# The order of the first tiles of a fused attention and two-MLP kernel, and the point at which its weights are loaded

**Profiler page.** One profiled execution on the slowest core, in us unless ns is written; L12 is line 12 of the kernel. 1 busy time (PEld: TensorE's weight loads), 2 busy tenths in 40 slices (PEclk: granted clock), 3 DMA queues, 4 the chain that ended last, 5 costly groups with the idle time before them and its releaser, 6 DMA issues.

```text
span 2588.3 us, 34864 instructions
## 1 busy us (share of the span) xinstructions
PE 2535.2 (98%) x11352; PEld 2121.6 (82%) x11352; DVE 2144.4 (83%) x2287; ACT 1721.7 (67%) x1980; POOL 161.6 (6%) x131
## 2 busy tenths in 40 slices
PE   6799999999999999999999999999999999999999
PEld 5588888888888888888888888888888888888887
DVE  5588888888888888888888878888888888888876
ACT  2467766676667766776667666676677667766666
POOL 3200000000000000000000000000000000000000
PEclk8899999999999999999999999999999999999999
DMA  5211133223411221123222432222112211242220
GB/s 188 59 45 45 45 60 74 45 45 52 82 45 37 45 65 37 37 42 67 38 37 37 46 64 37 37 45 65 37 37 44 65 37 37 41 68 37 33 36 10
DMA packets 208582, 129.23 MB, mean 50 GB/s; under 512 B 40352, under 2 KB 184992, under 8 KB 208544
## 3 DMA queue, kind: packets, MB, share of 16 engines
q1 hardware_dynamic: 207248, 125.20, 25.3%
q10 hardware_dynamic: 1296, 3.54, 0.3%
HBM read 42.07 MB, written 12.68 MB: 21 GB/s over the span
## 4 chain that ended last, share of the span: by engine, by line
PE 87%; SPq 4%; DMA 3%; DVE 3%; ACT 2%; issue 2%; ACTq 0%; DVEq 0%
PE sums L300 14%; PE sums L302 14%; PE sums L301 14%; PE h_bank L300 12%; PE h_bank L302 12%; PE h_bank L301 12%; SPq L219 4%; PE s_bank L300 3%; PE s_bank L301 2%; PE s_bank L302 2%; DMA pt_lo<-turned 2%; DVE pt_lo L727 1%; DVE act_hi L758 1%; DVE act_lo L751 1%; DMA probs<-kv_t 1%
## 5 line engine op out<-in xcount | busy, mean ns | idle before, releaser
L751 DVE TENSOR_TENSOR act_lo<-act_full,act_hi 128x1024 fp32r<-128x1024 f32 x768 | 1010.0, 1315 | 33.7 <-ACT act_hi L553 7.5
L758 DVE CAST act_hi<-act_full 128x1024 fp32r<-128x1024 f32 x765 | 552.8, 723 | 211.8 <-ACT act_full L574 127.4
L563 ACT ACTIVATE act_full<-h_bank 128x1024 f32<-128x1024 f32 x384 | 394.4, 1027 | 404.3 <-PE h_bank L302 365.2
L300 PE MATMUL h_bank<-in_hi,w_hi 128*128 128x512 f32 x1536 | 602.8, 392 | 7.1 <-POOL w_lo L896 4.6
L300 PE MATMUL sums<-act_hi,w_hi 128*128 128x512 f32 x1536 | 599.5, 390 | 4.5 <-DVE in_lo L779 2.4
L302 PE MATMUL sums<-act_lo,w_hi 128*128 128x512 f32 x1536 | 600.8, 391 | 0.0
L302 PE MATMUL h_bank<-in_lo,w_hi 128*128 128x512 f32 x1536 | 600.3, 391 | 0.0
L301 PE MATMUL h_bank<-in_hi,w_lo 128*128 128x512 f32 x1536 | 600.0, 391 | 0.0
L301 PE MATMUL sums<-act_hi,w_lo 128*128 128x512 f32 x1536 | 599.2, 390 | 0.0
L569 ACT ACTIVATE relu<-h_bank 128x1024 f32<-128x1024 f32 x384 | 393.0, 1023 | 155.0 <-PE h_bank L302 152.7
L574 ACT ACTIVATE act_full<-relu 128x1024 f32<-128x1024 f32 x384 | 407.5, 1061 | 10.8
(11 more groups left out here) (101 smaller groups left out, 1847.2 us busy)
## 6 DMA issues: line engine op xcount, KB each, us to landing
pt_lo<-turned SPq DMA_DIRECT2D x752, 96.0 KB
inv_b<-inv_row SPq DMA_DIRECT2D x48, 256.0 KB, 4.3
y_t<-w_raw SPq DMA_DIRECT2D x48, 256.0 KB, 4.1
q_raw<-q_t SPq DMA_DIRECT2D x47, 256.0 KB, 4.1
kv_late<-kv_t SPq DMA_DIRECT2D x12, 512.0 KB, 4.9
relu<-w_all SPq DMA_DIRECT2D x8, 256.0 KB, 5.5
probs<-kv_t SPq DMA_DIRECT2D x2, 512.0 KB, 10.5
turned<-kv_t ACTq DMA_DIRECT2D x2, 512.0 KB, 14.0
```

Of the source, the lines that this page charges most:

```text
L300: nc.tensor.matmul(out, w_parts[0], m_parts[0], start=start, stop=False)
L563: nc.scalar.activation(act_full[:, p % 2, :], h_bank[p % 2][:, :], ACT.Gelu_apprx_sigmoid)\
L751: nc.vector.tensor_tensor(act_lo[p % 4][:, :], act_full[:, p % 2, :], act_hi[p % 4][:, :].bitcast(F32), ALU.subtract).then_inc(act_split, 1)
L758: nc.vector.tensor_copy(act_hi[p % 4][:, :], act_full[:, p % 2, :]).then_inc(act_hi_done, 1)
```

**Starting point.**

| what | value |
|---|---|
| time, median of 3 runs | 2605.85 us (2605.34 to 2606.14) |
| the profiled execution, own time / span | 2590.11 us / 2588.3 us |
| mean granted TensorE clock | 0.993 |
| busy: PE, DVE, ACT, POOL | 2535.2, 2144.4, 1721.7, 161.6 us |
| chain that ended last, share of PE | 87% |
| inv_b<-inv_row, median from issue to landing | 4.3 us |
| q_raw<-q_t, median from issue to landing | 4.1 us |
| w_all chunks (256 KB each), issue to landing, medians by slot, 0 to 110 us | 3.9 to 5.5 us |

**Task.**

```python
# q: (2, 12288, 128) f32, kv: (2, 384, 32, 128) f32; w_in: (128, 2048), w_out: (2048, 128), twice
kv_pool = kv.reshape(B, H // 4, 4, W // 4, 4, C).mean(axis=(2, 4))
k = v = kv_pool.reshape(B, -1, C) @ w_sr                # 768 keys a batch
s = (q @ k.transpose(0, 2, 1)) / np.sqrt(C)
a = np.exp(s - s.max(-1, keepdims=True))
a /= a.sum(-1, keepdims=True) + 1e-09
x = a @ v
h = x @ moe_w_in
y1 = (h / (1 + np.exp(-1.702 * h))) @ moe_w_out          # the first MLP
y = np.square(np.maximum(y1 @ moe2_w_in, 0)) @ moe2_w_out # the second MLP
```

**Change tried.** The order of the first tiles is rewritten. Before, the scores of tiles 0, 1 and 2 are followed by the first half of tile 0, the first half of tile 1, the second half of tile 0. After, they are the scores of tiles 0 and 1 and one score of tile 2, then the first half of tile 0, its last down matmuls and the values of tile 1, the second half of tile 0, and the first half of tile 1; the rest of the scores of tile 2 and those of tile 3 are set between these. The scores of tile 0 go to four banks instead of two. The weights have landing places for twelve chunks instead of eight, and their loads wait for six pooled chunks instead of nine; the queries of tile 2 get a landing place of their own. The iteration t = 0 leaves the loop for straight code, and four instead of three high parts of tile 0 are made on ScalarE.

```diff
-EARLY_HI = (1, 3, 5)
+EARLY_HI = (1, 2, 4, 6)
...
-        early_bank = (1, 2, 1, 2, 1, 2, 0, 1, 2, 1, 2, 2)
-        early_free = (0, 0, 1, 2, 3, 4, 0, 5, 6, 8, 9, 11)
-        early_scores = [score_view((h_bank[0], h_bank[1], s_bank)[n]) for n in early_bank]
-        early_turned = [h_bank[0][:, 0:KEYS], sums[:, 0:KEYS]]
+        early_bank = (1, 2, 0, 3, 1, 2, 0, 1, 2, 2, 2, 2)
+        early_exp_free = {7: 5, 8: 6, 9: 9, 10: 10, 11: 11}
+        early_lo_free = {4: 1, 5: 2, 6: 3}
+        early_scores = [score_view((h_bank[0], h_bank[1], s_bank, sums)[n]) for n in early_bank]
+        early_turned = [(h_bank[0], h_bank[1], s_bank, sums)[n][:, 0:KEYS] for n in early_bank[0:SUB]]
...
-                return in_hi[0], in_lo[0]
+                return in_hi[1], in_lo[1]
...
-        w_slot = [kv_slot[n // 2][:, n % 2 * W_CHUNK:n % 2 * W_CHUNK + W_CHUNK] for n in range(8)]
+        w_place = [kv_slot[n] for n in (4, 5, 0, 1, 2, 3, 0, 1)]
+        w_slot = [w_place[n // 2][:, n % 2 * W_CHUNK:n % 2 * W_CHUNK + W_CHUNK] for n in range(W_CHUNKS)]
+        q_third = kv_slot[9][:, 0:TOK]
...
-            return 16 * t + 8 + p if not (isinstance(t, int) and t < 0) else p
+            if isinstance(t, int) and t < 1:
+                return 16 * (t + 1) + p
+            return 16 * t + 8 + p
         def second_pair(t, p):
-            return 16 * t + 16 + p if not (isinstance(t, int) and t == TILES - 1) else 16 * t + 8 + p
+            if isinstance(t, int) and t in (0, TILES - 1):
+                return 16 * t + 8 + p
+            return 16 * t + 16 + p
...
-            body(0, 0, 0)
...
+                sp.wait_ge(q_lo_done, 2 if isinstance(a, int) and a == 3 else a)
...
             def load_w(n):
-                if n < 8:
-                    sp.wait_ge(pooled_done, n // 2 + 1)
-                else:
-                    sp.wait_ge(w_lo_done, n - 7)
-                sp.dma_start(w_slot[n % 8], w_all[:, bass.ds(W_ORDER[n] * W_CHUNK, W_CHUNK)])\
-                  .then_inc(w_in[n % 8], 16)
+                sp.dma_start(w_slot[n], w_all[:, W_ORDER[n] * W_CHUNK:W_ORDER[n] * W_CHUNK + W_CHUNK])\
+                  .then_inc(w_in[n], 16)
...
             load_q(1)
-            sp.wait_ge(pooled_done, 3 * KV_CHUNKS // 4)
-            for n in range(8):
+            sp.wait_ge(pooled_done, KV_CHUNKS // 2)
+            for n in range(12):
                 load_w(n)
+            sp.wait_ge(pooled_done, 10)
+            sp.dma_start(q_third, q_t[:, 2 * TOK:3 * TOK]).then_inc(q_third_in, 16)
+            load_q(3)
             spread_inv(0)
             fetch_inv(0)
-            load_q(2)
-            for n in range(8, 13):
-                load_w(n)
-            load_q(3)
-            for n in range(13, W_CHUNKS):
+            for n in range(12, W_CHUNKS):
+                sp.wait_ge(w_lo_done, n - 7)
                 load_w(n)
             move_turned(1)
+            load_q(4)
             move_turned(2)
+            move_turned(3)
...
-                        pe.wait_ge(y2_copied, a - 2)
+                        pe.wait_ge(y2_copied, 1 if isinstance(a, int) and a == 2 else a - 2)
...
+            def pair(m, before, p, n, src, first_sum, half=None, ready=None, apart=False):
+                if apart and p == LAG - 1:
+                    for e in range(2):
+                        down(before, FF // 128 - 2 + e, n - LAG)
+                    for e in range(2):
+                        up(m, 2 * p + e, n, src)
+                    return
+                if apart and p == LAG:
+                    for e in range(2):
+                        up(m, 2 * p + e, n, src)
+                    first_sum()
+                    for e in range(2):
+                        down(m, e, n - LAG)
+                    return
...
-            early_score(0, 0)
-            early_score(0, 1)
             for j in range(SUB):
-                early_score((j + 2) // SUB, (j + 2) % SUB)
-                early_turn(j)
+                early_score(0, j)
+            early_turn(0)
+            early_turn(1)
+            early_score(1, 0)
+            early_turn(2)
+            early_score(1, 1)
+            early_turn(3)
             early_score(1, 2)
+            early_score(1, 3)
             for c in range(KC):
                 value(0, c, 0)
-            early_score(1, 3)
-            early_score(2, 0)
-            early_score(2, 1)
...
-            def early_values(p, e):
+            def next_score(a, j):
+                score(a, j, score_view(s_bank), SUB * a + j)
+            next_score(2, 0)
+            def between_up(p, e):
                 if (p, e) == (0, 0):
                     pe.wait_ge(exp_done, 2 * SUB - 1)
-                if (p, e) == (0, 2):
-                    early_score(2, 2)
-                    pe.wait_ge(exp_done, 2 * SUB + 2)
-                if (p, e) == (1, 2):
-                    early_score(2, 3)
-                if p in (5, 6):
-                    value(1, 3 * (p - 5) + e, 0)
-            first_half(-1, None, source(1), early_values, early_w(0))
+                if (p, e) == (1, 0):
+                    pe.wait_ge(exp_done, 2 * SUB)
+                if (p, e) == (4, 2):
+                    next_score(2, 1)
+            pe.wait_ge(x_lo_done, 1)
+            for p in range(PAIRS):
+                pair(0, None, p, first_pair(-1, p), source(0), lambda: None, between_up, early_w(0))
+            pe.wait_ge(w_lo_done, W_CHUNKS // 2)
+            for p in range(PAIRS - LAG, PAIRS):
+                if p == PAIRS - 1:
+                    value(1, 0, 0)
+                    value(1, 1, 0)
+                for e in range(2):
+                    down(0, 2 * p + e, first_pair(-1, p))
+            for c in range(2, KC):
+                value(1, c, 0)
+            next_score(2, 2)
+            def between_second_up(p, e):
+                if (p, e) == (3, 0):
+                    next_score(2, 3)
+                if p >= 4 and e == 1:
+                    next_score(3, p - 4)
+            pe.wait_ge(y1_lo_done, 1)
+            for p in range(PAIRS):
+                pair(1, None, p, second_pair(0, p), source(0), lambda: pe.wait_ge(x_copied, 2),
+                     between_second_up, early_w(1))
+            def between_last_up(p, e):
+                if 3 <= p <= 5 and e > 0:
+                    value(2, 2 * (p - 3) + e - 1, 0)
+            pe.wait_ge(w_lo_done, W_CHUNKS)
+            pe.wait_ge(x_lo_done, 2)
+            for p in range(PAIRS):
+                pair(0, 1, p, first_pair(0, p), source(1), lambda: None, between_last_up)
...
+            def split_third_q_hi():
+                act.wait_ge(q_third_in, 16)
+                act.wait_ge(scores_done, SUB)
+                nc.scalar.activation(q_hi[:, :], q_third, ACT.Copy).then_inc(q_hi_done, 1)
...
+                if isinstance(n, int) and n == 0:
+                    act.wait_ge(w_lo_done, 4)
...
-            split_q_hi(2)
+            split_third_q_hi()
             early_exp(1, 1)
             early_exp(1, 2)
-            split_x_hi(0, 0, 1)
             early_exp(1, 3)
-            for j in range(SUB):
-                early_exp(2, j)
-            first_half(-1, 0, None)
+            split_x_hi(0, 0, 0)
+            def next_exp(a, j):
+                exp(a, j, score_view(s_bank))
+            for p in range(PAIRS):
+                gelu(p, first_pair(-1, p))
+                if p in EARLY_HI:
+                    act_hi_too(p, first_pair(-1, p))
+                if p == 3:
+                    next_exp(2, 0)
+                if p == 6:
+                    split_pt_hi(1, 0)
+            next_exp(2, 1)
+            split_pt_hi(1, 2)
+            split_pt_hi(1, 4)
+            y1_hi(0, PAIRS - 1, PAIRS - 1, in_hi[0][:, :])
+            split_x_hi(1, 0, 1)
+            act.wait_ge(w_lo_done, W_CHUNKS)
+            for p in range(PAIRS):
+                rectify(p, second_pair(0, p), p)
+                if p == 2:
+                    next_exp(2, 3)
+                if p >= 4:
+                    next_exp(3, p - 4)
+                square(p, second_pair(0, p))
+                if p == 0:
+                    next_exp(2, 2)
+                if p == 1:
+                    split_q_hi(3)
+            for p in range(PAIRS):
+                gelu(p, first_pair(0, p))
+                if p == 2:
+                    copy_y2(0)
+                if p < 3:
+                    split_pt_hi(2, 2 * p)
+                if p == 3:
+                    split_q_hi(4)
+                if p == 6:
+                    split_x_hi(2, second_pair(0, PAIRS), 0)
...
+                    if isinstance(a, int) and a == 1:
+                        dve.wait_ge(q_lo_done, 3)
...
-            early_max(0, 0)
-            early_max(0, 1)
-            early_max(0, 2)
+            for j in range(SUB):
+                early_max(0, j)
             split_early_lo(0)
-            early_max(0, 3)
             split_early_lo(1)
             early_max(1, 0)
+            invert(0)
```

(156 more changed lines are left out.)

6 lines of the change are left out of this document (2 added, 4 removed).

**Forecast.** TensorE was taken to bound the kernel once going, so only the start could move: 10 us from an earlier first up matmul, plus 10 of later loss, minus 2 paid, 18 us less, 2588 us, range 2577 to 2600.

**Effect.** The kernel now needs 0.92% less time.

The changed kernel takes 2581.89 us (median of 4, 2580.90 to 2583.56) against 2605.99 us (2605.34 to 2607.23) before: 24.1 us less, ratio 0.9908, 95% interval 0.9890 to 0.9925.

The account below looks back on a forecast made before the run.

Parts of the forecast that it names:

- That TensorE bounds the steady tiles and only the start can move: Whole kernel: TensorE is busy 52.00 of 52 us from 118 to 170 us, so only the start can gain.
- First up matmul at 50 us, 10 us earlier: Start of the first tile's MLP: x near 48 us, first up matmul near 50 instead of 60.04 us.
- 36 + 8 + 4.3 us: Ahead of x: the reciprocals' trip through memory, 36 + 8 us and a fetch of 4.3 us, giving x near 48.
- Weight splits over near 60 us: Weight chunk splits in the start: they should end near 60 us and stop colliding with VectorE.
- The forecast's reverse case, 2614 us: Start: early weight loads delay last keys and values 3 us, second half stalls on y1 at half clock; slower, chance 0.05.
- Some 10 us of the later loss won back and 2 us paid: From 50 to 170 us, 33 us are lost; some 10 come back, 2 are paid for scores moved behind the start.
- the stall behind the third tile's query load: Before x: ScalarE stands at these queries' split, GpSimd 17.51 us; they load after the reciprocals' 7.85 us, taking 6.67 more.
- the collisions of the weight splits with VectorE: In the start: late weight splits collide with VectorE; the change should end this, with splits over near 60 us.
- the low clock: TensorE from 50 to 118 us: granted clock 0.77, against 0.97 afterwards; still low when the MLP begins.

**Why the prediction was right, and where its sum was not.**

The forecast was 2588 us, 18 us less, in a range of 2577 to 2600; measured were 24.1 us less. Point by point:

- That TensorE bounds the steady tiles and only the start can move: right. The first store of a finished tile is issued at 159.7 us instead of 183.2 (185.9 in a second profile of the old kernel), and from there to the last store both kernels take nearly the same, 2417.0 and, in the old kernel's second profile, 2414.8 us (2402.7 in its first, in which one wait that varies between executions was 10 us shorter).
- First up matmul at 50 us, 10 us earlier: nearly right, 51.84 instead of 60.04, 8.2 us. The trip of the reciprocals through memory, for which x (the attention output) waits, was put at 36 + 8 + 4.3 us; their fetch took 4.48 us, but their store 10.48, not 7.85. With the new loads in the old order it took 10.50 us, with the old loads in the new order 8.60.
- Weight splits over near 60 us: right, 59.05. The forecast's reverse case, 2614 us, did not come. Loads released after six pooled chunks do not delay the keys and values: the last pooling starts at 21.92 us instead of 21.79. Waiting for nine in the changed kernel took 2583.3 us, inside the uncertainty. Nor did y1, the first MLP's output, stall the second half or leave the clock low: TensorE is busy 9.73 of the 10 us from 80 to 90 us, where it begins, at a granted clock of 1.00.
- Some 10 us of the later loss won back and 2 us paid, so 8 us after the first up matmul: this is the term that was mis-sized. From the first up matmul to the first store the old kernel takes 123.2 us (125.0 in the second profile) and the changed one 107.9, so 15 to 17 us are won there.
- The reasons given for the loss were the stall behind the third tile's query load, the collisions of the weight splits with VectorE, and the low clock. They were weighed wrong. With all the new loads in the old order the stall was gone, yet the first up matmul started at 59.02 us and the kernel took 2601.8 us, only 4.1 less. With the new order and the old loads the weight splits ended at 86.0 us, later than in the old kernel (78.35), and most of the gain was there all the same. With dummy matmuls that held the old kernel's TensorE at the full clock from 50 to 90 us it took 2601.2 against 2604.9, 3.7 less; since the dummies held some real matmuls back, this is a lower bound.
- So the causes that the forecast names for the loss make, as measured, 4.1 + 3.7 = 7.8 us. The order it used only for the first matmul, which was to follow x by 2 instead of 6.6 us (it follows by 2.2); in the 10 us to be won back later the order is not named, and there it was the larger part. That the sum still came within 6.1 us of the measured gain is partly luck.

**The main cause is the order of the engines' programs: the new order with the old loads gave 15.7 of the 24.1 us** (2590.1 against 2605.9; its interval, 9 to 17 us, lies apart from that of the new loads alone, 1 to 6). In the old order waits for the second and third tile stood in front of matmuls and gelus of the first tile that were ready to run. Three such places were put back into the changed kernel one at a time:

- The second tile's values between the up matmuls of the sixth and seventh pair: TensorE stands 4.60 us for their split and ScalarE then idles 5.72 and 3.98 us. The first store comes 9.4 us later, some 8 of them by this, and the ratio to before goes from 0.9908 to 0.9955.
- The third tile's scores, maxima and exponentials ahead of the first gelu: the gelu starts at 63.74 instead of 56.14 us, TensorE then stands 4.56 us for it as in the old kernel, the first store comes 6.7 us later, and the gain falls from 24.1 to 16.0 us (ratio 0.9940, its interval just overlapping that of the changed kernel).
- The second tile's last score, maximum and exponential behind x: through the third tile's one early score they hold the first up matmul to 57.53 us, and the first store comes 5.0 us later (ratio 0.9941). How this part acts inside the old order was not measured.

With the 6.8 us of the old loads (first store at 166.5 us in the new order) these make 27.9 us, against the 26.2 us (23.5 by the first profile) between before and the changed kernel. By time the four losses are 8, 12, 9 and 8 to 11 us, about 40 in all and well above the 24.1 gained. So they overlap, or some are overstated by the spread between executions, and they are no shares of the gain. One part of the order was never undone: that the first tile's second half follows its first half directly, ahead of the second tile's first half. What that is worth stays open.

The early loads are worth 4 us in the old order and 8 us in the new one (15.7 to 24.1), two figures that the intervals do not tell apart. In the old order, taking the query load off the chain only uncovered the reciprocals' trip and the exponentials behind it: the first gelu moved from 71 to 70 us. The clock rises as a consequence of the order, too. TensorE was granted 0.74 to 0.77 of 2.4 GHz from 50 to 118 us in the old kernel, 0.78 with the new loads alone, 0.93 with the new order alone and 0.96 with both. In the old kernel it was 0.50, the 1.2 GHz level, from 50 to 60 us, where a wait of 9.77 us ended at 52.98; 0.82 from 60 to 70; and 0.66 from 70 to 80, where a wait of 4.56 us ended at 72.42. The Trainium skill, page "TensorE: Matmul & The Clock Gate", section "HAM oscillation — how this bites in real kernels", describes such a fall of the clock at repeated waits; the trace agrees, with these three stretches. By that page a kernel gains by keeping TensorE at the high clock; here that alone gave 3.7 us or somewhat more.

The new order has a price as well: exponentials between gelus. Between 50 us and its first store the changed kernel loads ScalarE's tables five times (1283 ns each), the old one three times. The Trainium skill, page "ScalarE: Activation LUTs", section "What ACT_TABLE_LOAD costs", gives the same 1283 ns for the load, and names a drain besides, which the timeline here does not show as a time of its own. The same page's rule to group functions by table set (section "Table sets: the hidden batching unit") would keep the third tile's exponentials together ahead of the first gelu. That was measured: with the third tile's exponentials ahead of the first gelu the changed kernel loads three times, 2.6 us less, and the kernel took 8 us more in all.

**What to carry to other kernels.**

In the prologue of a pipelined kernel, look at what stands in each engine's program between a ready operation and its turn, before looking at loads. A wait for a later tile in front of the first tile's work can cost more than its own length, since the engine that it feeds then idles: here TensorE stood 4.60 us, ScalarE then 5.72 and 3.98 us. When a load is the last wait in the chain, ask which wait ends just before it, since removing the load gains only the distance to that one. And when two profiled executions differ by another amount than the timed ones, find an event that stands at the same place in both programs, with the same work behind it, and compare there. Here the first store serves: it came 23.5 to 26.2 us earlier, as the times say. The first finished output would have misled: it came 51 us earlier, because its work had been put in front of other work.

**What the runs showed of the hardware.**

- The store of 512 reciprocals, 2 KB written by a transposing pattern, took 7.85 to 8.60 us from its issue to the issue of the fetch that waits for it in the four profiles with the old loads, and 10.35 to 10.50 us in the six with the early loads. The fetch behind it was shorter there, 4.2 to 4.9 us instead of 6.0 to 6.6.
- The same wait for the transposed probabilities' split took 4.9 us in one execution of the old kernel and 15.4 us in another, over the stretch from 170 to 2570 us, with the same program. In the set of runs where before took 2616 us it was 25.6 and 21.5 us in two variants of the changed kernel (15.3 in the changed kernel itself, in another set). What sets it was not found.
- 116 dummy matmuls of 128 columns held the clock at 1.00 from 50 to 90 us, where it was 0.67 without them, and the kernel gained only 3.7 us by it. 55 of them in a row took 12.44 us, 0.23 us each, and held the score behind them back by 1.1 us.
